# Step 1's scans ahead of step 0's solver chain, and one job list for every step

## The diff under test

The list of jobs is now written out: START for what stands ahead of the steps, STEP for each of the steps 0 to 4, LAST for step 5. A word is stage:step:c:batch, its step counted from g (from -1 in START, so that 1 is step 0 there and 2 is step 1); "sub" takes the next stage of that step's chain; a word with a fourth number is the first half of a job, which only TensorE does apart. Step 1's scans stand ahead of step 0's split and chain, its scaling and half of its grams inside that chain, and 16 of its chain's stages beside step 0's merge. In the steps, the grams have so far come by halves of the heads, kind 0 then 1, with the last two (kind 1) between "diag" and "mt"; the last two there are now of kind 0. The loads of r and v for step 0 go out behind that of w for step 1. Waits that name the last gram now name both kinds.

```diff
-    order = each("scan", 0) + one("weights", 1) + one("at", 0) + each("decays", 0) + each("keys", 0) + one("ends", 0)
-    order += kind(0, 1) + one("eye", 0) + one("split", 0)
-    order += interleave(kind(0, 0) + each("ta", 0) + each("tb", 0, 1) + each("tb", 0, 0) + each("akv", 0), subs(0, 0, Q - 1))
-    order += one("unsplit", 0) + one("eye", 1) + merge(0, [], []) + each("scan", 1)
...
+START = """
+scan:1:0:0 scan:1:0:1 scan:1:0:2 scan:1:0:3 weights:2:0:0 at:1:0:0 decays:1:0:0 decays:1:0:1 decays:1:0:2 decays:1:0:3
+keys:1:0:0 keys:1:0:1 keys:1:0:2 keys:1:0:3 ends:1:0:0 gram:1:1:0 gram:1:1:1 gram:1:1:2 gram:1:1:3 eye:1:0:0
+scan:2:0:0 scan:2:0:1 scan:2:0:2 scan:2:0:3 fetch:0 split:1:0:0 ta:1:0:0 ta:1:0:1 sub:1 ta:1:0:2 sub:1 ta:1:0:3 sub:1
+gram:1:0:0 gram:1:0:1 sub:1 gram:1:0:2 sub:1 gram:1:0:3 sub:1 at:2:0:0 tb:1:1:0 sub:1 tb:1:1:1 sub:1 tb:1:1:2 sub:1
+tb:1:1:3 sub:1 tb:1:0:0 tb:1:0:1 sub:1 tb:1:0:2 sub:1 tb:1:0:3 sub:1 halve:0 akv:1:0:0 sub:1 akv:1:0:1 sub:1 akv:1:0:2
+sub:1 akv:1:0:3 sub:1 put:0 fetch:1 sub:1 keys:2:0:0 sub:1 keys:2:0:1 sub:1 keys:2:0:2 keys:2:0:3 sub:1 ends:2:0:0
+sub:1 halve:1 sub:1 decays:2:0:0 sub:1 decays:2:0:1 decays:2:0:2 sub:1 decays:2:0:3 sub:1 put:1 sub:1 weights:3:0:0
+gram:2:1:0 sub:1 gram:2:1:1 sub:1 gram:2:1:2 sub:1 gram:2:1:3 sub:1 unsplit:1:0:0 eye:2:0:0 split:2:0:0 mj:1:0:0
+mj:1:0:1 sub:2 diag:1:0:0 sub:2 mt:1:0:0 sub:2 mt:1:0:1 sub:2 pu:1:0:0 sub:2 pu:1:1:0 sub:2 gram:2:0:0 sub:2
+gram:2:0:1 sub:2 pu:1:0:1 sub:2 pu:1:1:1 sub:2 gram:2:0:2 sub:2 gram:2:0:3 sub:2 pu:1:0:2 sub:2 pu:1:1:2 sub:2
+pu:1:0:3 sub:2 pu:1:1:3 sub:2
+"""
+STEP = """
+sat:0:0:0 ta:1:0:0 sat:0:0:1 ta:1:0:1 sa:0:0:0 ta:1:0:2 scan:2:0:0 ta:1:0:3 sa:0:0:1 tb:1:1:0 sa:0:0:2 tb:1:1:1
+scan:2:0:1 sa:0:0:3 tb:1:1:2 tb:1:1:3 st:0:0:0 akv:1:0:0 st:0:0:1 scan:2:0:2 akv:1:0:1 st:0:0:2 akv:1:0:2 st:0:0:3
+akv:1:0:3 scan:2:0:3 xn:0:0:0 xn:0:0:1 xn:0:0:2 sub:1 xn:0:0:3 y:0:0:0 tb:1:0:0 sub:1 fetch:0 y:0:0:1 tb:1:0:1 y:0:0:2
+sub:1 tb:1:0:2 y:0:0:3 tb:1:0:3 halve:0 sub:1 xt:0:0:0 xt:0:0:1 sub:1 at:2:0:0 sat:0:1:0 sat:0:1:1 sub:1 sa:0:1:0
+sa:0:1:1 put:0 sub:1 sa:0:1:2 sa:0:1:3 keys:2:0:0 sub:1 keys:2:0:1 st:0:1:0 sub:1 st:0:1:1:0 fetch:1 st:0:1:1 st:0:1:2
+sub:1 st:0:1:3 keys:2:0:2 keys:2:0:3 sub:1 xn:0:1:0 halve:1 xn:0:1:1 sub:1 xn:0:1:2 xn:0:1:3 sub:1 ends:2:0:0 y:0:1:0
+y:0:1:1 put:1 sub:1 y:0:1:2 y:0:1:3 sub:1 unsplit:1:0:0 eye:2:0:0 gram:2:1:0 fetch:2 gram:2:1:1 gram:2:0:0 gram:2:0:1
+gram:2:1:2 gram:2:1:3 halve:2 mj:1:0:0 mj:1:0:1 diag:1:0:0 gram:2:0:2 gram:2:0:3 mt:1:0:0:0 put:2 mt:1:0:0 xt:0:1:0
+xt:0:1:1 pu:1:0:0 pu:1:1:0 mt:1:0:1 pu:1:0:1 pu:1:1:1 pu:1:0:2 weights:3:0:0 pu:1:1:2 pu:1:0:3 pu:1:1:3 decays:2:0:0
+decays:2:0:1 decays:2:0:2 decays:2:0:3 split:2:0:0 sub:2 sub:2 sub:2 sub:2 sub:2 sub:2 sub:2 sub:2 sub:2 sub:2 sub:2
+sub:2 sub:2 sub:2 sub:2 sub:2
+"""
+LAST = """
+sat:0:0:0 sat:0:0:1 tables:0:0:0 sa:0:0:0 sa:0:0:1 st:0:0:0 st:0:0:1 sa:0:0:2 sa:0:0:3 xn:0:0:0 xn:0:0:1 st:0:0:2
+y:0:0:0 y:0:0:1 xt:0:0:0 sat:0:1:0 xn:0:0:2 st:0:1:0 y:0:1:0 rows:0:0:0 st:0:0:3 xn:0:0:3 st:0:1:1 y:0:1:1 y:0:0:2
+y:0:0:3 xt:0:0:1 sat:0:1:1 st:0:1:2 st:0:1:3 late:0:0:1 y:0:1:2 y:0:1:3 rows:0:0:1
+"""
...
+    solved = [0] * STEPS
+    def jobs(words, g):
+        out = []
+        for word in words.split():
+            stage, *numbers = word.split(":")
+            n = [int(x) for x in numbers]
+            step = g + n[0]
+            if stage in ("fetch", "halve", "put"):
+                number = n[0] + 2 + 3 * g if g >= 0 else n[0]
+                if number < len(PIECES):
+                    out.append((stage, 0, 0, number))
+            elif step >= STEPS:
+                continue
+            elif stage == "sub":
+                out.append((stage, step, 0, solved[step]))
+                solved[step] += 1
+            else:
+                job = (stage, step, n[1], n[2])
+                out.append(("part", job, n[3], 2) if len(n) > 3 else job)
+        return out
+    order = jobs(START, -1)
+    for g in range(STEPS - 1):
+        order += jobs(STEP, g)
+    order += jobs(LAST, STEPS - 1)
+    families = {}
+    for job in order:
+        if job[0] in UNITS or job[0] in COUNTED:
+            families.setdefault(job[:2] if job[0] == "pu" else job[:3], []).append(job)
+    numbered = {}
+    for family in families.values():
+        numbered.update(zip(family, sorted(family, key=lambda job: (job[3], job[2]))))
+    return [("part", numbered[job[1]], *job[2:]) if job[0] == "part" else numbered.get(job, job) for job in order]
+COUNTED = ("scan", "decays", "keys")
+UNITS = {"ta": 4, "tb": 4, "gram": 8, "akv": 8, "mj": 16, "mt": 16, "pu": 4, "sat": 8, "sa": 4, "st": 4, "xn": 8, "y": 4, "xt": 8}
...
         def load_a(g):
             if g:
-                fill_of(sp, ("gram", g - 1, 1, NB - 1))
+                for kind in range(2):
+                    fill_of(sp, ("gram", g - 1, kind, NB - 1))
...
         def load_kb(g, b):
             if g:
-                fill_of(sp, ("gram", g - 1, 1, 2 * (b // 2) + 1))
+                for kind in range(2):
+                    fill_of(sp, ("gram", g - 1, kind, 2 * (b // 2) + 1))
...
         load_v(0)
-        for c in range(2):
-            load_chunk(0, c)
...
             if stage == "weights":
                 load_w(g)
+                if g == 1:
+                    for cc in range(2):
+                        load_chunk(0, cc)
...
@@ TensorE's program
+        begun = {}
         for job in order:
+            final = job[0] != "part"
+            if not final:
+                job, portion, portions = job[1:]
...
+            lo = begun.get(job, 0)
+            hi = UNITS[stage] if final else UNITS[stage] * (portion + 1) // portions
+            begun[job] = hi
-            if n > 1:
+            if n > 1 and lo == 0:
                 pe.wait_ge(drained[bank], n - 1)
...
-            last.then_inc(filled[bank], 1)
+            if final:
+                last.then_inc(filled[bank], 1)
```

More of the change, by code:

```diff
@@ L39 @@
 PIECES += [("last", lo, lo + 768) for lo in range(0, LAST_TILES, 768)]
-def attention_jobs():
[L43 to L64, removed]
-        return out
[L67 to L90, removed]
-    order = each("scan", 0) + one("weights", 1) + one("at", 0) + each("decays", 0) + each("keys", 0) + one("ends", 0)
-    order += kind(0, 1) + one("eye", 0) + one("split", 0)
-    order += interleave(kind(0, 0) + each("ta", 0) + each("tb", 0, 1) + each("tb", 0, 0) + each("akv", 0), subs(0, 0, Q - 1))
-    order += one("unsplit", 0) + one("eye", 1) + merge(0, [], []) + each("scan", 1)
[L96 to L133, removed]
@@ L136 @@
-NOT_PSUM = ("weights", "fetch", "halve", "put", "tables", "rows", "late", "scan", "at", "decays", "keys", "ends", "eye", "split", "sub", "unsplit", "diag")
+START = """
+scan:1:0:0 scan:1:0:1 scan:1:0:2 scan:1:0:3 weights:2:0:0 at:1:0:0 decays:1:0:0 decays:1:0:1 decays:1:0:2 decays:1:0:3
+keys:1:0:0 keys:1:0:1 keys:1:0:2 keys:1:0:3 ends:1:0:0 gram:1:1:0 gram:1:1:1 gram:1:1:2 gram:1:1:3 eye:1:0:0
+scan:2:0:0 scan:2:0:1 scan:2:0:2 scan:2:0:3 fetch:0 split:1:0:0 ta:1:0:0 ta:1:0:1 sub:1 ta:1:0:2 sub:1 ta:1:0:3 sub:1
@@ L139, in first_tables @@
+COUNTED = ("scan", "decays", "keys")
+UNITS = {"ta": 4, "tb": 4, "gram": 8, "akv": 8, "mj": 16, "mt": 16, "pu": 4, "sat": 8, "sa": 4, "st": 4, "xn": 8, "y": 4, "xt": 8}
+NOT_PSUM = ("part", "weights", "fetch", "halve", "put", "tables", "rows", "late", "scan", "at", "decays", "keys", "ends", "eye", "split", "sub", "unsplit", "diag")
 def first_tables(nc, ctx, dram):
@@ L161, in attention @@
     order = attention_jobs()
+    whole = [job for job in order if job[0] != "part"]
     place = {}
@@ L335, in _ @@
         load_v(0)
-        for c in range(2):
-            load_chunk(0, c)
         sp.dma_start(conv[:, :, :].rearrange("p f k -> p (f k)"), dram["conv"]).then_inc(s_conv, 16)
-        for stage, g, c, b in order:
+        for stage, g, c, b in whole:
             more = g + 1 < STEPS
@@ L410, in _ @@
         nc.gpsimd.memset(flat[:, 0:Q * Q:Q + 1], 1.0).then_inc(s_ones, 1)
-        for job in order:
+        for job in whole:
             stage, g, c, b = job
@@ L684, in _ @@
             t = ps[bank]
-            if n > 1:
+            lo = begun.get(job, 0)
+            hi = UNITS[stage] if final else UNITS[stage] * (portion + 1) // portions
+            begun[job] = hi
+            if n > 1 and lo == 0:
                 pe.wait_ge(drained[bank], n - 1)
-            heads = range(b * NH, (b + 1) * NH)
-            pairs = range(b * 4, b * 4 + 4)
             last = None
@@ L692, in _ @@
                 pe.wait_ge(s_at, 2 * (g + 1))
-                for i in range(4):
+                for i in range(lo, hi):
                     last = nc.tensor.transpose(t[:, 128 * i:128 * i + 128], at[:, 4 * b + i, :], ident[:, :])
             elif stage == "tb":
-                for i in range(4):
+                for i in range(lo, hi):
                     last = nc.tensor.transpose(t[:, 128 * i:128 * i + 128],
@@ L703, in _ @@
```

(12 more changed lines are left out.)

## The computation

```python
state = np.zeros((B, H, D, D))                      # B, H, S, D = 4, 8, 768, 40
for t in range(S):
    y[:, :, t] = np.einsum('bhd,bhde->bhe', rt, state)
    Sa = np.einsum('bhde,bhe->bhd', state, at)
    state = state * wt[:, :, None, :] - np.einsum('bhd,bhe->bhde', Sa, bt) + np.einsum('bhd,bhe->bhde', vt, kt)
# then, on y as x (4, 768, 320):
h = relu(x @ w_in); x = (h * sigmoid(conv3(h))) @ w_out
u = x + real(fft2(x)); out = u + relu(layernorm(u) @ w_ch1) @ w_ch2
```

## Where the time went without the edit

| what | value |
|---|---|
| time, median of 3 runs | 968.92 us (963.24 to 969.3) |
| profiled execution, its own time | 959.85 us |
| profiled execution, span | 957.9 us |
| mean granted TensorE clock | 0.944 |
| TensorE matmul busy | 846.9 us, 88% |
| VectorE busy | 594.8 us, 62% |
| ScalarE busy | 386.5 us, 40% |
| GpSimd busy | 173.3 us, 18% |

### One profiled run, no edit

How to read it: one execution, slowest core, us unless ns; L and a number is a source line. 1 busy time by engine, 2 the same in 40 slices (tenths; PEclk the granted TensorE clock), 3 DMA queues, 4 the chain that set the end, 5 groups by cost and what they waited for, 6 DMA issues and landing times.

```text
span 957.9 us, 29178 instructions
## 1 busy us (share of the span) xinstructions
PE 846.9 (88%) x12649; PEld 810.1 (85%) x12649; DVE 594.8 (62%) x1187; ACT 386.5 (40%) x732; POOL 173.3 (18%) x191
## 2 busy tenths in 40 slices
PE   0638987997998998979689899999999999999998
PEld 0638877987887988879679789999999999999998
DVE  7692996775875785371357665766467574775622
ACT  1325314524524525425156344642456324562311
POOL 2016154083074083223000000000000000000000
PEclk9859997998997997998979999999999999999999
DMA  9611626377276476157581010000200011000000
GB/s 307 226 41 66 209 87 204 126 234 240 83 238 205 138 232 216 54 152 213 210 349 53 1 50 21 1 1 2 70 21 1 1 45 27 22 1 1 22 21 21
DMA packets 56095, 100.96 MB, mean 105 GB/s; under 512 B 28241, under 2 KB 40274, under 8 KB 51538
## 3 DMA queue, kind: packets, MB, share of 16 engines
q1 hardware_dynamic: 55970, 99.11, 31.5%
HBM read 76.40 MB, written 22.70 MB: 103 GB/s over the span
## 4 chain that ended last, share of the span: by engine, by line
PE 40%; DVE 8%; ACT 1%; issue 1%; DVEq 0%; ACTq 0%
PE psum L1369 18%; PE psum L1429 9%; PE psum L1395 8%; PE psum L1449 2%; DVE stats L1238 1%; PE psum L1465 1%; DVE res L1248 1%; DVE hid L1184 1%; DVE res L1229 1%; DVE tok L1240 1%; DVE xn L1173 1%; DVE cv L1261 1%; DVE res L1230 1%; DVE cv L1259 1%; DVE gs L1179 0%
## 5 line engine op out<-in xcount | busy, mean ns | idle before, releaser
L1369 PE MATMUL psum<-xn,w 128*128 128x384 f32 x640 | 125.2, 339 | 0.2 <-DVE xn L1173 0.2
L1369 PEld LDWEIGHTS psum<-xn,w 128*128 128x128 f32 x640 | 110.5, 188 | 1.1 <-issue 0.6
L1369 PE MATMUL psum<-xs,w 128*128 128x384 f32 x512 | 97.7, 344 | 11.1 <-PEq L1580 8.9
L1369 PEld LDWEIGHTS psum<-xs,w 128*128 128x128 f32 x512 | 91.8, 194 | 11.5 <-issue 11.5
L1395 PE MATMUL psum<-w,gs 128*128 128x320 f32 x576 | 90.2, 311 | 4.2 <-DVE gs L1179 4.1
L1395 PEld LDWEIGHTS psum<-w,gs 128*128 128x128 f32 x576 | 86.4, 188 | 6.0 <-DVE gs L1179 6.0
L552 DVE TENSOR_TENSOR score<-bank,mask 128x512 f32<-128x512 f32 x48 | 32.5, 688 | 66.4 <-PE bank L778 65.5
L535 DVE TENSOR_TENSOR inv<-inv,outer 128x31 f32<-128x31 f32 (+15 forms) x186 | 64.9, 349 | 6.4
L715 PE MATMUL bank<-at,kb 64*32 64x32 f32 (+1 forms) x1536 | 30.4, 231 | 39.3 <-DVE kb L504 21.6
L533 DVE TENSOR_TENSOR outer<-low,inv 128x31 f32<-128x31 f32 (+15 forms) x186 | 62.0, 333 | 4.3
L1259 DVE SCALAR_TENSOR_TENSOR cv<-hp,conv,cv 128x768 f32<-128x768 f32 x32 | 32.6, 1018 | 51.5 <-ACT cv L1070 51.5
(11 more groups left out here) (129 smaller groups left out, 1659.3 us busy)
## 6 DMA issues: line engine op xcount, KB each, us to landing
kb<-in_kb SPq DMA_DIRECT2D x24, 512.0 KB, 6.0
rt<-in_rt SPq DMA_DIRECT2D x12, 1024.0 KB, 6.9
w_in<-in_tables SPq DMA_DIRECT2D x13, 499.0 KB, 3.5
high_scratch<-w_in SPq DMA_DIRECT2D x13, 499.0 KB, 3.8
low_scratch<-w_in SPq DMA_DIRECT2D x13, 499.0 KB, 4.1
w_in<-in_w SPq DMA_DIRECT2D x6, 1040.5 KB, 5.3
at<-in_a SPq DMA_DIRECT2D x6, 1024.0 KB, 5.3
zt<-in_vt SPq DMA_DIRECT2D x12, 512.0 KB, 8.6
```

The source lines that it names most:

```text
L1369: last = mm(ps[bank][:, 0:HALF], a[:, 128 * f:128 * f + 128], y[:, HALF * half:HALF * (half + 1)], start=(i == 0), stop=(i == len(every) - 1))
```

## On the chip

Change in run time: -0.58%.

| | before | after |
|---|---|---|
| median of 20 runs | 968.75 us (958.99 to 974.97) | 961.41 us (953.97 to 969.07) |
| profiled execution, its own time | 959.85 us | 958.99 us |
| profiled execution, span | 957.9 us | 957.2 us |
| mean granted TensorE clock in it | 0.944 | 0.943 |

The ratio of the times is 0.9942, with a 95% interval of 0.9914 to 0.9970: a gain of 0.6%, 5.6 us by the ratio (0.0058 x 968.75) and 7.3 us by the medians. The two profiled executions differ by less than the medians (957.9 - 957.2 = 0.7 us), since that of before is a quick one among its runs. So the traces are used for where the time went, and the runs for how much.

The account below looks back on a forecast made before the run. The recurrence was taken as paced by TensorE's job order and VectorE's solver chain, the mixers as untouched. 968.9 us less 15 at the start and 3 in later steps gave 951 us, range 937 to 964.

Parts of the forecast that it names:

- a gain of 15 us at the start: Start of the recurrence: 17.5 us gained in the first mj interval, less a chain starting about 2.6 us later.
- The first interval between two mj jobs was to lose 17.5 us: Step 1's scans, scaling and first grams move earlier, so the 85.7 us interval becomes like the later 68.2 us.
- the chain to start 2.6 us later: VectorE, before the first chain: scans of 10.6 us go in front, 8.06 us of idle time absorbs part.
- The later steps were to lose 3 us: Later recurrence steps: grams the split needs come first, taking waits out of VectorE, 3 us over all steps.
- The way to the other side: Four later steps: bank waits and lower TensorE clock cost 5 us each, 20 us, giving 974 us; slower by over 1%: 0.08.

Follow-up runs that it names:

- the first experiments: Four kernels run together: changed kernel with grams in old order 964.05 us, last split behind diag 953.76, pieces in old places 948.42, old repeated list 945.15.

## Afterwards

### Why the prediction was wrong

The prediction was 951 us with a range of 937 to 964, by a gain of 15 us at the start and 3 us later. The kernel took 961.41 us: inside the range, but with a gain of 5.6 to 7.3 us instead of 18.

The main cause: the new list also moved the jobs fetch, halve and put, which split the mixers' tables beside the recurrence, and the load of w, and the prediction priced that at nothing. With these jobs back in their old places and all else changed, the kernel took 948.4 us, 0.9747 (0.9676 to 0.9818) of the time before, 13.0 us less than the changed kernel. The largest part is one halve job, the split of the last piece on GpSimd: put behind another job in one step, it gave 953.8 us, 7.7 us less, and so most of the 10.4 us by which the prediction missed.

- **The first interval between two mj jobs was to lose 17.5 us, the chain to start 2.6 us later: nearly right.** The interval went from 85.7 to 70.1 us, 15.6 less, the chain started 2.6 us later, and the second mj came 12.9 us earlier, where 15 were expected. With the new start and otherwise the old lists of steps 0 to 5 the time was 948.1 us, 0.9892 (0.9795 to 0.9989) of that before, and with the new list of step 5 as well 945.2 us, 0.9742 (0.9695 to 0.9789).
- **The later steps were to lose 3 us, since the grams that the split needs come first: this step failed, and its sign.** It asked what the chain's split (the transpose on VectorE that opens it) needs, and not what stands ahead of the split in VectorE's list: the masks of the two grams behind diag. VectorE waited at the masks instead: 43.7 us from 150 to 425 us, where its waits at the split and the masks were 36.4. The split started 11.1 us behind mj on the mean of steps 1 to 4, before the change 8.7. With the table pieces and the load of w back in their old places and the grams in the new order it was 8.2: the new order was worth some 0.6 us a step there, and the moved pieces cost 2.9. The three intervals behind the second mj, 73.8, 70.8 and 70.3 us, became 74.0, 74.5 and 74.5, 8.1 us more. Putting the grams back in their old order alone changed nothing: 964.1 us, 0.9957 (0.9925 to 0.9989), against 0.9942. The step also left out GpSimd and the queue of SyncE, whose order the same list sets.
- **What took its place, first part: shown.** In step 4's list the last piece's split now stands ahead of diag. GpSimd waited 11.16 us for that piece's fetch, which had left its queue behind the stores of y, and copied the diagonal blocks 11.6 us after they were there; TensorE stood 7.51 us. With that one job behind diag the wait was 0.65 us and the time 953.8 us.
- **Second part: the size is shown by medians, the place is not.** The other moved pieces and the load of w are worth 5.3 us more (953.8 to 948.4). With them back the chain's split started 8.2 us behind mj instead of 11.1, and TensorE's stops inside mj were 1.19 to 2.03 us, against 3.06 to 4.50. Yet the three intervals stayed at 222.9 us against 223.0, so these stops are not shown to be the loss. A reading that fits the stops: the third piece's fetch used to wait in the queue for the second piece's stores and kept 1.5 MB of r and v behind it until 3.4 us after the start of mj (step 2); moved behind, it lets them go 2.8 us ahead of it. With the last halve behind diag and that load issued only behind mj, the stops were 2.03 us or less and the kernel took 943.0 us, on another chip, against 953.8. Its interval of the ratio (0.9677 to 1.0015) shows no gain, and the edit delays a piece's stores and a load of w as well. How much is the load's is open.
- **What stays open.** With the whole old repeated list behind the new start, the three intervals were 219.2 and 218.8 us in two traces, where the kernel before had 214.9. So about half of their 8 us may be a price of the new start itself.
- **Not seen: the list of step 5 was changed too.** Between two kernels that differ in it alone the wait in front of the mixers' first matmul fell from 7.53 to 2.21 us, but that matmul came only 0.6 us sooner after the last mj; what the new order is worth is not shown.
- **The way to the other side was named by place, and half by mechanism.** "Bank waits and a lower TensorE clock" in the later steps were to cost 20 us. The loss was in the later steps, but its shown part is a GpSimd job in front of another. In one pair of intervals with equal clock (0.95) and equal busy time (63.51 and 63.48 us) the step was 3.7 us longer. The clock did cost something in the profiled execution, 5.0 us in the last interval (0.84 instead of 0.94), but the executions as a whole had the same clock, 0.944 and 0.943.

### What to carry to other kernels

Where all engines walk one list, a moved job moves in every engine and queue that takes a part of it: follow the DMA queue and the helper engine as well, and ask at each moved job which job of the same engine now stands behind its wait. When jobs are reordered to take out a wait, ask whether the same engine now waits at the next job ahead of the one that was to be freed. A fetch that waits in a queue also holds back what stands behind it; before it is moved, look at that. When a sure gain measures small, put the parts of the change back one by one: here one word in one step was worth as much as the whole measured gain (7.7 and 7.3 us).

### What the runs showed of the hardware

TensorE stops in the middle of jobs, at a fixed distance in its instruction stream. Counted in matmuls through the trace, successive stops after the change are 125, 127 (steps 1 and 2), 125, 126, 127 (step 3) and 125, 127 (step 4) apart, whatever job stands there; so are those of before (125, 125, 127, 126 in step 2). A matmul and its weight load are two instructions, so this is a block of some 250 to 256, and the instruction queue moved 1.67 MB in 102 packets, 16.4 KB each. The Trainium skill says in "Advanced Engine Details and Errata", section ISA Cache, that a line of that cache is 16 KB, 256 instructions; the trace agrees with that size. By this reading a block of short matmuls is through before the next one is there; that the fetch of the block is what is late was not measured by itself, only that a stop at the same place is 4.50 us with 1.5 MB of loads just issued and 2.03 us with them, and a piece's stores, issued later.

The faster kernels also ran at a higher mean granted clock: the 13 runs of the kernel before that went with the first experiments had 0.924 to 0.941, those with the old repeated list behind the new start 0.947 to 0.955. It does not go with the stops: the kernel before had the shortest ones in all, 20.4 us around four merges, and a kernel with 27.2 us of them and the old order of the grams had 0.932 to 0.945. Part of the gain measured in runs may be clock, which would fit that the medians differ by more (23.0 us) than the spans of the two traces (957.9 - 942.3 = 15.6 us). No run separates the two.
